# Attention scores of a fused kernel: two heads by two query halves in the four quarters of TensorE's array

## The chip, the cores and the metric

One core of a Trainium2 chip. The metric is the device time of one execution in microseconds (us). Three executions of the kernel before took 350.13, 350.32 and 350.92 us; the median is 350.32.

## The reference, cut to what matters

Three stages follow each other: an attention with a window and sinks, a mixture of attention experts, and a gated layer that mixes tokens. The change touches the first alone.

```python
# q, k, v: 2 batches x 8 heads x 768 positions x 64, float32
scores = scale * np.matmul(q, k.transpose(0, 1, 3, 2))
is_sink = pos[None, :] < 4
rel = pos[:, None] - pos[None, :]
in_window = (rel >= 0) & (rel < 128)
scores = np.where(is_sink | in_window, scores, -1e9)
a = softmax(scores)
attn_out = np.matmul(a, v)
```

## The kernel before, in words

The 16 heads are taken as 8 pairs; the two heads of a pair lie in partitions 0 to 63 and 64 to 127 of the query and key buffers. The 768 queries of a head are 6 tiles of 128 (T = 6, tile t). A query can see 128 keys back and the 4 sinks, so the keys are laid out in blocks of 132: 4 sinks, then 128 keys. For tile t > 0, `score_tile` (L1297) computes, for each of the two heads, 128 queries by 260 columns (WIN): 128 keys of the block before, 4 sinks, 128 keys of the tile's own block. For t = 0 it is 132 columns (BLK). Each head's product goes to a PSUM bank of its own; two tiles, u = 0 and u = 1, use banks 0, 1 and 2, 3.

On VectorE `select_tile` (L866) then copies, where a triangular mask says so, the own block's columns (132 to 259) over those of the block before (0 to 127). After that, each query's 128 window keys and the 4 sinks stand in columns 0 to 131. `mask_tile` (L875) scales, masks and takes the extreme of each row, into Pa, with one instruction for each head. ScalarE's `exp_tile` (L570) takes the exponential with its sums. TensorE's `turn_group` (L1316) transposes two tiles of both heads at a time; ScalarE (L585) and VectorE (L902) copy them out of PSUM, and `weigh_keys` (L1338) multiplies them with the values (L1356) and, once for a pair, with the sinks' values (L1365).

The steps are groups of two tiles, three to a pair, 24 in all. The order on each engine is written out by hand. On TensorE, after a start in which weight products (`fuse`, L1469) stand between score groups, step i runs `score_tile(i + 2, 0)`, `turn_group(i)`, `score_tile(i + 2, 1)`, `weigh_keys(i - 1)` and, at the end of a pair, `turn_sinks` (L1334). The waits that bear on the change:

- `score_tile` waits until VectorE has masked the tile before the last (`masked`), whose banks it overwrites; at t = 0 also for the pair's queries and keys.
- VectorE's `select_tile` and, at t = 0, `mask_tile` wait for `scored`, raised by the tile's last product.
- Once for a pair GpSimd gathers the exponentials of the sinks (L449) and adds to the sums (L458); VectorE takes the reciprocal (L920), placed between the selection and the masks of a tile; TensorE turns the sinks (L1334), VectorE copies them (L911, after the group's own copy L902), and `weigh_keys` of the pair's last group waits for that. The inverses also travel to memory and back in two DMAs on SP's queue (L346, L351), and GpSimd scales the pair's result with them (L465, L467).
- GpSimd's order in one pass: steps of the next pair's values (L427, after the values' DMA), high and low part of an x of the pair before (L472, L474), weight strips (L434, L437), gathered sinks (L449), sums (L458), scaling (L465).
- The first projection of the next stage (L1287) waits for the first six weight strips.

Of the kernel before, what the change touches and what calls it, by code (L numbers as in the profile page):

```python
# [24 lines left out]
P = 128  # L25
B, H, S, D = 2, 8, 768, 64
# [97 lines left out]
def fused_attention_experts_gated(nc, qT, kT, v, vsink, w_b, w_oT, w_in, g_ln, w_sgT, b_sg, w_out, out):  # L124
    ctx = ExitStack()
    with ctx:
        def sb(name, shape, dt=F32, stack=ctx):
            return stack.enter_context(nc.sbuf_tensor(name, shape, dt))
# [52 lines left out]
        with ExitStack() as st:  # L181
# [8 lines left out]
            kd = [sb(f"kd{s}", [P, KEXT], F32, st) for s in range(2)]  # L190
# [8 lines left out]
            qd = [sb(f"qd{s}", [P, S], F32, st) for s in range(2)]  # L199
# [45 lines left out]
        banks = ctx.enter_context(nc.psum_tensor("banks", [P, 8, BANK], F32))  # L245
# [1036 lines left out]
        def _(pe):  # L1282
# [10 lines left out]
            def wait(name, n):  # L1293
                if n > 0:
                    pe.wait_ge(s_[name], n)

            def score_tile(i, u):  # L1297

                p, g = divmod(i, GROUPS)
                s, t = p % 2, 2 * g + u  # L1300
                if t == 0:
                    pe.wait_ge(qk_in[s], 32 * (p // 2 + 1))
                wait("masked", 2 * (T * p + t) - 2)
                c, w = (SINK, BLK) if t == 0 else ((t - 1) * BLK + SINK, WIN)
                for h in range(2):
                    half = slice(h * D, (h + 1) * D)
                    last = nc.tensor.matmul(banks[:, 2 * u + h, 0:w], qd[s][half, t * P:(t + 1) * P], kd[s][half, c:c + w],  # L1307
                                            start=True, stop=True)
                last.then_inc(s_["scored"], 1)

            def score_group(i):

                score_tile(i, 0)
                score_tile(i, 1)
# [252 lines left out]
            for i in range(FIRST_STEADY, STEPS):  # L1567
                if i + 2 < STEPS:
                    score_tile(i + 2, 0)
                if i == STEPS - 1:  # L1570
                    project("k", 0, 0, "masked", 2 * T * PAIRS)
                turn_group(i)
                if i + 2 < STEPS:
                    score_tile(i + 2, 1)
                weigh_keys(i - 1)
                if i % GROUPS == GROUPS - 1:
                    turn_sinks(i // GROUPS)
# [193 lines left out]
```

## Time and profile before

| | |
|---|---|
| Median of three executions | 350.32 us |
| The profiled execution: its own time | 350.17 us |
| The profiled execution: span of the core | 347.9 us |
| TensorE matmul busy | 338.9 us, 97% of the span |
| TensorE weight load busy | 285.7 us, 82% |
| VectorE busy | 185.4 us, 53% |
| ScalarE busy | 163.4 us, 47% |
| GpSimd busy | 120.6 us, 35% |
| Score matmuls, L1307 | 192 records, 30.5 us busy |

In the profile PE is TensorE's matmul side and PEld its weight loads, DVE is VectorE, ACT ScalarE, POOL GpSimd and SP SyncE, which issues the DMAs. One float32 product of L1307 shows up as two matmul records and two weight loads. Matmul records overlap: their ends are modelled and include the way through the array, so the distance from one start to the next says what an instruction takes up, not its duration. Lines are those of the kernel before.

### The profile page before, as it was taken

The page shows a single profiled execution, that of the slowest core. Times are in us where ns is not written, and L with a number is a line of the kernel's source. Part 1 is how long each engine was busy: PE and PEld are TensorE (multiplying, and loading weights), DVE is VectorE, ACT ScalarE, POOL GpSimd, SP SyncE. Part 2 cuts the span into 40 slices and gives each one's busy share as a digit, 9 for nine tenths or more (in the row PEclk, how much of TensorE's full clock was granted, in tenths as well). Part 3 has the DMA queues.
Part 4 walks back from the last instruction along what each step waited for, and adds up shares of the span by engine and source line. Part 5 has one row for each costly group of instructions (what it writes and reads, how often), then busy time and mean ns, then how long its engine had stood idle before and what let it go on. Part 6 is the DMA issues. An engine that isn't in the chain of part 4 may idle for free.

```text
span 347.9 us, 7109 instructions
## 1 busy us (share of the span) xinstructions
PE 338.9 (97%) x2640; PEld 285.7 (82%) x2640; DVE 185.4 (53%) x587; ACT 163.4 (47%) x464; POOL 120.6 (35%) x142
## 2 busy tenths in 40 slices
PE   7898999999999999999999999999999999999996
PEld 3576666666798898799988888999988889999886
DVE  2993677777334665846175665975578000355000
ACT  3864588877415556546355575541144115111111
POOL 5581677974806035410001478680022000000000
PEclk9999999999999999999999999999999999999999
DMA  8750665564231100000000133320000210000111
GB/s 286 275 177 7 213 220 197 194 219 150 71 106 33 32 1 2 2 1 2 2 0 2 32 95 90 105 62 0 2 0 4 88 60 30 2 1 0 49 74 60
DMA packets 13809, 25.64 MB, mean 74 GB/s; under 512 B 1648, under 2 KB 6096, under 8 KB 13776
## 3 DMA queue, kind: packets, MB, share of 16 engines
q1 hardware_dynamic: 13776, 25.20, 22.1%
q8 instruction: 21, 0.34, 0.4%
q14 instruction: 12, 0.10, 0.1%
HBM read 22.00 MB, written 3.19 MB: 72 GB/s over the span
## 4 chain that ended last, share of the span: by engine, by line
PE 95%; ACT 2%; DVE 1%; issue 1%; DVEq 0%; ACTq 0%
PE banks L1518 14%; PE banks L1287 13%; PE banks L1288 13%; PE banks L1289 13%; PE banks L1307 7%; PE banks L1356 6%; PE banks L1444 6%; PE banks L1416 6%; PE banks L1399 6%; PE banks L1469 3%; PE banks L1325 3%; PE banks L1365 2%; PE banks L1540 1%; ACT Pa L576 1%; PE banks L1425 1%; PE banks L1334 1%
## 5 line engine op out<-in xcount | busy, mean ns | idle before, releaser
L576 ACT ACTIVATE Pa<-Pa,NMa 128x132 f32<-128x132 f32 x96 | 37.6, 395 | 7.5 <-DVE NMa L888 7.0
L665 ACT ACTIVATE Pb<-Pb,NM 128x128 f32<-128x128 f32 (+5 forms) x48 | 31.7, 661 | 19.0 <-DVE NM L1033 19.0
L1144 DVE SCALAR_TENSOR_TENSOR G<-banks,g_col,b_row 128x384 f32<-128x384 f32 x16 | 9.9, 618 | 51.2 <-PE banks L1518 50.5
L1033 DVE CUSTOM_DVE_ANT_0 Pb<-banks,causal 128x128 f32<-128x128 f32 (+5 forms) x48 | 27.7, 621 | 14.9 <-PE banks L1399 14.8
L1518 PE MATMUL banks<-w_sgL,vnH 128*128 128x384 f32 x96 | 32.4, 338 | 0.0
L1307 PE MATMUL banks<-kd,qd 64*128 64x260 f32 (+1 forms) x192 | 30.5, 407 | 1.4 <-DVE NMa L888 1.0
L714 ACT ACTIVATE gH<-G 128x384 fp32r<-128x384 f32 x16 | 8.4, 525 | 43.0 <-DVE G L1147 43.0
L888 DVE CUSTOM_DVE_ANT_0 Pa<-banks,win 128x132 f32<-128x132 f32 x96 | 23.8, 290 | 8.4 <-PE banks L1307 7.6
L518 POOL TENSOR_TENSOR yS<-RI,gate_w 128x768 f32<-128x768 f32 x4 | 5.9, 1479 | 53.3 <-DVE RI L1056 53.3
L1416 PE MATMUL banks<-ident,Pb 128*128 128x128 f32 x168 | 23.2, 276 | 0.0
L1307 PEld LDWEIGHTS banks<-kd,qd 64*128 64x128 f32 x192 | 14.5, 185 | 10.3 <-issue 4.4
L872 DVE COPY_PREDICATED banks<-own,banks 128x256 f32<-128x256 int32 x40 | 16.9, 426 | 10.7 <-PE banks L1307 10.5
L1287 PE MATMUL banks<-xH,wbH 128*128 128x384 f32 x64 | 22.5, 352 | 0.0
L720 ACT ACTIVATE O<-banks 128x512 f32<-128x512 f32 x11 | 6.6, 597 | 32.4 <-PE banks L1289 32.4
L1289 PE MATMUL banks<-xH,wbL 128*128 128x384 f32 x64 | 21.7, 339 | 0.0
L1288 PE MATMUL banks<-xL,wbH 128*128 128x384 f32 x64 | 21.7, 338 | 0.0
L1416 PEld LDWEIGHTS banks<-ident,Pb 128*128 128x128 f32 x168 | 18.9, 141 | 3.3 <-issue 2.3
L1518 PE MATMUL banks<-w_sgH_first,vnH 128*128 128x384 f32 x64 | 21.5, 336 | 0.0
L1518 PE MATMUL banks<-w_sgH_first,vnL 128*128 128x384 f32 x64 | 21.5, 335 | 0.0
L1356 PE MATMUL banks<-PTa,va 128*64 128x128 f32 x192 | 18.5, 284 | 2.5 <-DVE PS L911 1.4
L902 DVE TENSOR_TENSOR PTm<-banks,before 128x512 f32<-128x512 f32 (+1 forms) x24 | 14.3, 597 | 10.4 <-ACT PTa L585 10.4
L1288 PE MATMUL banks<-w_outL,gH 128*128 128x512 f32 (+1 forms) x52 | 19.5, 375 | 0.0
(177 smaller groups left out, 930.5 us busy)
## 6 DMA issues: line engine op xcount, KB each, us to landing
kd<-in_kT SPq DMA_DIRECT2D x8, 396.0 KB, 4.4
qd<-in_qT SPq DMA_DIRECT2D x8, 384.0 KB, 5.3
va<-in_v SPq DMA_DIRECT2D x8, 384.0 KB, 3.7
R<-inverses SPq DMA_DIRECT2D x16, 192.0 KB, 3.3
out<-O SPq DMA_DIRECT2D x11, 256.0 KB, 2.0
raw<-in_w_sgT SPq DMA_DIRECT2D x9, 256.0 KB, 2.7
w_in_raw<-in_w_in SPq DMA_DIRECT2D x2, 1024.0 KB, 8.7
raw<-in_w_b SPq DMA_DIRECT2D x8, 193.0 KB, 3.4
```

Of the source, the lines that this page charges most:

```text
L576: nc.scalar.activation(Pa[s][:, h, t, 0:BLK], Pa[s][:, h, t, 0:BLK], ACT.Exp, bias=NMa[:, s, h, t:t + 1], scale=-1.0, accum_out=RSa[:, s, ...
L665: nc.scalar.activation(Pb[e][t][:, :], Pb[e][t][:, :], ACT.Exp, bias=NM[:, e, t:t + 1], scale=-1.0, accum_out=RS[:, 2 * duo + e, t:t + 1]) ...
L888: nc.vector.tensor_tensor_reduce(out=Pa[s][:, h, t, 0:BLK], in0=banks[:, 2 * u + h, 0:BLK], in1=m[:, :], scale=-SCALE, scalar=3.0e38, op0= ...
L1033: nc.vector.tensor_tensor_reduce(out=o, in0=i0, in1=m, scale=-SCALE, scalar=3.0e38, op0=ALU.add, op1=ALU.min, accum_out=NM[:, e, t:t + 1]) ...
L1287: nc.tensor.matmul(out, aH, bH, start=(n == 0), stop=False)
L1288: nc.tensor.matmul(out, aH, bL, start=False, stop=False)
L1289: last = nc.tensor.matmul(out, aL, bH, start=False, stop=(n == k - 1))
L1307: last = nc.tensor.matmul(banks[:, 2 * u + h, 0:w], qd[s][half, t * P:(t + 1) * P], kd[s][half, c:c + w], start=True, stop=True)
L1356: last = nc.tensor.matmul(banks[h * D:(h + 1) * D, A_SUM + t // G3, at], dva[s][:, h, t - 1, :] if step else va[s][:, h, t, :], PTm[:, t - ...
L1399: last = nc.tensor.matmul(banks[:, bank, 0:cols], a[half, t * P:(t + 1) * P], x[half, i * cols:(i + 1) * cols], start=(part == 0), stop=(p ...
L1416: last = nc.tensor.transpose(banks[:, TURN_BANKS[e], (i - first_block) * P:(i - first_block + 1) * P], Pb[e][t][:, j * P:(j + 1) * P], ide ...
L1518: last = nc.tensor.matmul(banks[:, MIX_BANK + i % 2, 0:HALF], a[:, s, c], x, start=(s == 0 and n == 0), stop=(s == T - 1 and n == 2))
```

## The change

For tiles with t > 0, from the third group on (i >= 2), each head's product is split in two: queries 0 to 63 of the tile over columns 0 to 195, and queries 64 to 127 over columns 64 to 259. Queries of the first half see no key of their own block beyond its 64th, those of the second half none of the first 64 keys of the block before, so these columns are not computed. The first half's results go to PSUM partitions 0 to 63, the second half's to 64 to 127 of the same bank. Each product now has 64 rows (one head) and 64 stationary columns (one half), over 196 moving columns. What is not computed keeps what the bank held; the selection doesn't read it or overwrites it. The order of issue is head 0 first half, head 0 second half, head 1 first half, head 1 second half; the last raises `scored` as before. The first two groups and all tiles with t = 0 are computed whole, as before.

```diff
                 c, w = (SINK, BLK) if t == 0 else ((t - 1) * BLK + SINK, WIN)
+                whole = t == 0 or i < 2
                 for h in range(2):
                     half = slice(h * D, (h + 1) * D)
-                    last = nc.tensor.matmul(banks[:, 2 * u + h, 0:w], qd[s][half, t * P:(t + 1) * P], kd[s][half, c:c + w],
-                                            start=True, stop=True)
+                    for f in range(1 if whole else 2):
+                        rows, at = (slice(0, P), slice(0, w)) if whole else (slice(f * D, (f + 1) * D), slice(f * D, f * D + w - D))
+                        last = nc.tensor.matmul(banks[rows, 2 * u + h, at], qd[s][half, t * P + rows.start:t * P + rows.stop],
+                                                kd[s][half, c + at.start:c + at.stop], start=True, stop=True)
                 last.then_inc(s_["scored"], 1)
```

## Rows read from the trace of the kernel before

**Rows 1.** The page: busy us, share, instructions; then tenths in 40 slices.
```profile
PE 338.9 (97%) x2640; PEld 285.7 (82%) x2640; DVE 185.4 (53%) x587; ACT 163.4 (47%) x464; POOL 120.6 (35%) x142
...
PE   7898999999999999999999999999999999999996
...
PEclk9999999999999999999999999999999999999999
```

**Rows 2.** The page: the chain that ended last, share of the span by line.
```profile
PE banks L1518 14%; PE banks L1287 13%; PE banks L1288 13%; PE banks L1289 13%; PE banks L1307 7%; PE banks L1356 6%; PE banks L1444 6%; PE banks L1416 6%; PE banks L1399 6%; PE banks L1469 3%; PE banks L1325 3%; PE banks L1365 2%; PE banks L1540 1%; ACT Pa L576 1%; PE banks L1425 1%; PE banks L1334 1%
```

**Rows 3.** Groups by line, forms kept apart: count, busy us, mean ns, idle before.
```profile
L1307 PE MATMUL banks<-kd,qd 64*128 64x260 f32 x160 | 27.1, 423 | 1.0 <-DVE NMa L888 1.0
```

**Rows 4.** Windows, one pair: stretch, its us, busy us (instructions), PEclk, DMA, GB/s.
```profile
76.28:85.59 9.31, 9.31 (x107) 6.18 (x106) 6.85 (x37) 7.24 (x28) 5.25 (x7) 1.00 0.56 185
```

**Rows 5.** Timeline of TensorE, 79.6 to 83 us: start, us, engine, line, operation.
```profile
79.60 0.89 PE L1365 MATMUL banks<-PS,vs 32*64 32x128 f32 x24
...
81.43 0.71 PE L1307 MATMUL banks<-kd,qd 64*128 64x260 f32 x4
82.07 0.66 PE L1356 MATMUL banks<-PTa,va 128*64 128x128 f32 x8
82.56 0.39 PE L1356 MATMUL banks<-PTm,dva 128*64 128x128 f32 x4
```

**Rows 6.** The same in slices of 0.1 us, weight loads (PEld) and matmuls.
```profile
81.54 0.19 PEld L1307 LDWEIGHTS banks<-kd,qd 64*128 64x128 f32 x2
...
81.75 0.39 PE L1307 MATMUL banks<-kd,qd 64*128 64x260 f32 x2
...
82.07 0.14 PEld L1356 LDWEIGHTS banks<-PTa,va 128*64 128x64 f32 x2 [0.34 <-issue]
...
82.07 0.20 PEld L1356 LDWEIGHTS banks<-PTa,va 128*64 128x64 f32 x4 [0.34 <-issue]
```

**Rows 7.** Timeline of TensorE at the start of the kernel.
```profile
11.54 1.03 PE L1307 MATMUL banks<-kd,qd 64*128 64x132 f32 x8 [0.33 <-DMA qd<-in_qT]
13.49 0.63 PE L1325 MATMUL banks<-ident,Pa 128*128 128x128 f32 x4 [0.92 <-ACT PTa L585]
...
23.53 1.15 PE L1307 MATMUL banks<-kd,qd 64*128 64x260 f32 x8
24.61 1.20 PE L1469 MATMUL banks<-w_inH,woH 128*128 128x512 f32 x4
```

**Rows 8.** Timeline of GpSimd, 47 to 57 us.
```profile
47.13 1.82 POOL L465 TENSOR_TENSOR xU<-xU,R 128x768 f32<-128x768 f32 x1 [0.97 <-DMA R<-inverses]
49.65 1.54 POOL L427 TENSOR_TENSOR dva<-va 128x640 f32<-128x640 f32 x1 [0.70 <-DMA vs<-in_vsink]
...
55.59 0.38 POOL L449 TENSOR_SCALAR sinks<-Pa 128x24 f32<-128x24 f32 x2
56.05 0.20 POOL L458 TENSOR_SCALAR RIa<-RSa 128x12 f32<-128x12 f32 x1
```

**Rows 9.** Timeline of VectorE, 56 to 59 us.
```profile
56.29 0.23 DVE L920 RECIPROCAL sinks<-RIa 128x12 f32<-128x12 f32 x1
...
56.81 0.08 DVE L888 DVE_READ_ACCUMULATOR2_ANT NMa<- 128x1 f32 x1
...
58.43 0.28 DVE L911 COPY PS<-banks 128x128 f32<-128x128 f32 x1
```

**Rows 10.** Timeline of TensorE: tile 14, tile 28 and the pair's last weighing.
```profile
36.33 0.71 PE L1307 MATMUL banks<-kd,qd 64*128 64x260 f32 x4
...
57.66 0.71 PE L1307 MATMUL banks<-kd,qd 64*128 64x260 f32 x4
...
59.52 0.44 PE L1356 MATMUL banks<-PTa,va 128*64 128x128 f32 x4
```

**Rows 11.** Timelines of GpSimd and TensorE at the end of the stage.
```profile
88.91 0.87 POOL L437 TENSOR_TENSOR wbL<-raw,wbH 128x386 fp32r<-128x386 f32 x1
...
91.74 0.44 PE L1287 MATMUL banks<-xH,wbH 128*128 128x384 f32 x1
```

## The prediction

> **What bounds the kernel now.** I read the page's busy shares and slices first. TensorE is busy 338.9 of 347.9 us and its granted clock reads 9 in every slice, the full 2.4 GHz level, so nothing is to be had from the clock [rows 1]. The chain that ended last is TensorE almost throughout, and the score matmuls of L1307 carry 7% of it, some 24 us; the wide ones are 160 records, two for each of 80 products [rows 2, 3]. So a shorter score tile can be worth something only where TensorE waits for no one. The windows say where that is: in the steady part of the first attention, from 36.3 us to about 88 us, one pair of heads takes 9.31 us (76.28 to 85.59), TensorE is busy for all of it, VectorE for 6.85 and ScalarE for 7.24 [rows 4]. With 0.75 us less TensorE work in a pair, both still have over 1.3 us to spare.
>
> **What a score tile costs.** The timeline of one tile, cut into fine slices, gives the parts. The tile starts at 81.43 and the next kind of matmul at 82.07: 0.64 us [rows 5]. Its weight loads come in two twos, the second at 81.54, and its matmul records in two twos, the second at 81.75 [rows 6]. Each float32 product is thus two passes, and the two heads (64 rows each) run side by side: load 0.11, first pass 0.21 to 0.22 (81.54 to 81.75), second pass the same, and 0.10 until the next kind of tiling starts. 260 columns in 0.217 are 0.83 ns a column; the 128-column products of L1356 confirm it: eight records, two side by side, take 0.49 (82.07 to 82.56), which is a load of 0.055 and four passes of 0.109 [rows 5].
>
> **The same in quarters.** 196 columns make a pass of 0.164 us. The load is of 64 columns: in L1356, whose products also have 64, two loads end after 0.14 and four after 0.20, so the second two follow 0.06 behind [rows 6]; I take 0.055. The change of tiling stays at 0.10 (the same before and after L1356 and L1365). If all four quarters run side by side: 0.055 + 2 x 0.164 + 0.10 = 0.48, and with four issues instead of two 0.49. That is **0.15 us less per tile**. That four can run at once is not in the trace in just this form. Bounds: at best four at once, at worst one after another, 0.055 + 4 x 0.164 + 0.10 = 0.81. Nearest rows: L1356 has two column halves over the same rows at once, L1307 two row halves at once, and L1365 (four products of 32 rows, two in each column half) runs 24 records in 0.89 us, tail included; 24 passes of 0.109 in a row would be 2.6 us [rows 5]. Rows and columns are both shared out there. I take four at once. The doubled number of loads and matmuls (eight each) costs nothing beside that: L1365 issues 24 in the same kind of stretch.
>
> Two quarters of one head share their rows. In the tile before, the second pass's weights are loaded from 81.54, while the first pass streams over the same rows until 81.75, and L1356 starts two products over all rows together [rows 5, 6]. The Trainium skill's page TensorE: Matmul & The Clock Gate (Part 3, What overlaps and what doesn't) says that a weight load overlaps running matmuls only where their row group differs. By that rule the two quarters of a head would go one after the other, and the change would cost time (third rival); the trace speaks against the rule here.
>
> **How many tiles, and where the gain stays.** Tiles with t = 0 and the first four stay whole: 37 of 48 change. Number them in order of issue, six to a pair.
> - Tiles 4, 5 and 7, before 12.5 us: nothing. What comes next waits for others: the query load at 11.54, ScalarE's copy at 13.49 [rows 7]. That cover would have to vanish for them to count.
> - Tiles 8, 9 and 10, 11 stand in twos between the weight products. Such a two takes 1.08 (23.53 to 24.61) [rows 7] and would take 0.055 + 4 x 0.164 + 0.10 = 0.81: 0.26 each, **0.5 us** together. What follows them (products, copies, sink turn) is one chain from TensorE, so all of it moves. Low end 0, if a weight split comes late.
> - Tiles 14 to 47, from 36.33 on [rows 10], are 34, five of them with t = 0: 29 x 0.15 = **4.35 us**.
> - VectorE's selection and masks read the same columns as before, with unchanged shapes: 0. Each reader waits for the same one signal on the last product.
>
> **What is late next.** TensorE being shortened, GpSimd's order of work does not move with it. In the third and fourth pair GpSimd runs without a break from 49.65, where the value load lands, through the steps of values, the high and low part of an x and a weight strip, to the gathered sinks at 55.59 and the sums at 56.05 to 56.25 [rows 8]. VectorE's reciprocal at 56.29 waits for that, and stands ahead of the masks of tile 26, which end at 56.89; tile 28 (at 57.66) needs their bank [rows 9, 10]. The slack was 0.77. Between 36.33 and 57.66 lie 12 quartered tiles, 1.8 us. GpSimd's stretch hangs on the inverses of the pair before, with only two quartered tiles ahead of them (0.3). So, counted from the same start, the masks end at 56.59 and tile 28 starts at 56.63 rather than 55.86: 0.77 lost. Then VectorE runs tile 27, the values' copy and the sinks' copy back to back; that last one, at 58.43 for 0.28, comes 0.35 sooner, ending at 58.36. The weighing matmuls, at 59.52 before, would want 59.52 - 2.1 + 0.77 = 58.19 and start at 58.4 [rows 9, 10]. **Loss in that pair: 1.0 us.** The next pair has no strip ahead of the sinks, and from then on GpSimd waits for ScalarE's exponentials there; I put no further loss. At the end of the stage the weight strip needed for the first projection is ready at 89.78, the projection starts at 91.74 [rows 11]: 1.96 us of slack, and the loads and sinks ahead of it come earlier along with TensorE. After that TensorE's slices read 9 until the last [rows 1], so the lead is carried to the end.
>
> Sum: 0.5 + 4.35 - 1.0 = 3.85 us less. The profiled execution took 350.17 us, 2.3 more than its span, and gives 346.3; the median of the runs shown is 0.15 higher: **346.5 us**.
>
> **The rivals.**
> - No lag behind GpSimd: the transfers come sooner by the whole lead and GpSimd with them. For it: it was idle before several transfers (0.97 at 47.13, 0.70 at 49.65) [rows 8]. Against: from 49.65 on it has no gap to give. 4.85 less: 345.5.
> - A larger lag: the inverses and the loads keep their landing times, the next pair loses up to 1 us as well, and the early 0.5 is swallowed. 348.0.
> - Slower: the quarters of one array go one after another. Place: each quartered score tile; price 0.81 against 0.64, 0.17 x 29 = 4.9, and 0.39 more for each of the two early twos: 5.7 in all, 356. It decides from three passes in a row: 0.055 + 3 x 0.164 + 0.10 = 0.65 is as long as now. Against: L1356 and L1365 [rows 5]. The Trainium skill's rule above would bring this about for the two quarters of a head.
> - No change: passes of one product issued in an order that leaves three in a row, 0.65 a tile: 350.3. Against: the interleaved twos of rows 6.
> - That a narrower product is not shorter (the change does not do what it says) is as good as excluded: 0.109 at 128 columns, 0.217 at 260 [rows 5, 6].
>
> **How the numbers follow.** Forecast 0.60, no lag 0.15, larger lag 0.08, three in a row 0.06, one after another 0.11. The measurement tells 0.2% (0.7 us) from no change. Faster is the first three, 0.83; same 0.06; slower 0.11. The range takes in the first three, with 0.01 us on the quarter tile either way (0.3 in all): 345.1 to 348.6.
>
> **What would show it.** Each steady score tile from its start to the next kind 0.48 to 0.49, with four matmul records within some 0.03 us; pairs of 8.56 us late in the stage; a wait of TensorE near 56 us for VectorE's mask or sinks copy, with GpSimd without a gap before it; the first projection about 3.8 us sooner than 91.74, and the distance from there to the end unchanged. Wrong, if the four records of a pass start 0.16 us apart, if the pair stays above 9 us with TensorE idle in it, or if a wait appears behind 95 us.

## The result, and the profile after

The changed kernel takes 348.82 us (median of 6 executions, 346.86 to 349.69) against 350.42 for the kernel before in the same comparison: ratio 0.9936, 95% interval 0.9916 to 0.9955. That is 1.6 us less at the median. Two more comparisons of the same kernel, below, gave ratios of 0.9962 and 0.9940. The profiled execution was the fastest of its six: 346.86 us, span 344.7, so 3.3 us below the profiled one of before. This difference between one trace and the median needs an explanation of its own.

From the page: span and busy shares, granted clock, and the chain that ended last, to be set beside [rows 1, 2].

```profile
span 344.7 us, 7405 instructions
...
PE 334.3 (97%) x2788; PEld 282.2 (82%) x2788; DVE 186.5 (54%) x587; ACT 162.5 (47%) x464; POOL 122.8 (36%) x142
...
PEclk9999999999999999999999999999999999999999
...
PE 89%; DVE 4%; DMA 2%; POOL 2%; issue 1%; ACT 1%; SPq 1%; DVEq 0%; POOLq 0%; ACTq 0%
```

The last of these lines read as follows on the page of the kernel before:

```profile
PE 95%; ACT 2%; DVE 1%; issue 1%; DVEq 0%; ACTq 0%
```

TensorE still bounds the kernel, but less exclusively: DMA and POOL now stand in the chain. In the groups by line, the quartered products (L1310 now) are these; [rows 3] has their counterpart of 27.1 us, for 40 tiles where these are 37.

```profile
L1310 PE MATMUL banks<-kd,qd 64*64 64x196 f32 x296 | 20.3, 351 | 0.1
```

One score tile late in the stage, from TensorE's timeline, with fine slices of it for the first pass and for the weight loads:

```profile
82.66 0.56 PE L1310 MATMUL banks<-kd,qd 64*64 64x196 f32 x8
83.16 0.66 PE L1328 MATMUL banks<-ident,Pa 128*128 128x128 f32 x4
...
82.66 0.40 PE L1310 MATMUL banks<-kd,qd 64*64 64x196 f32 x4
...
82.66 0.15 PEld L1310 LDWEIGHTS banks<-kd,qd 64*64 64x64 f32 x4
...
82.66 0.21 PEld L1310 LDWEIGHTS banks<-kd,qd 64*64 64x64 f32 x8
```

Start of the tile to the next kind of matmul is now 0.49 to 0.50 us (0.64 before, [rows 5]). Four matmul records stand in the first slice, within 0.40 us from the first start to the last end, where a single one is put at 0.38: they start within some 0.02 us of each other. Four loads end within 0.15 us and all eight within 0.21, so the second pass's weights are in place 0.06 behind the first's. Four quarters go side by side, in two passes. One steady pair, in the windows (columns as in [rows 4]):

```profile
73.83:82.41 8.58, 8.58 (x128) 5.72 (x126) 6.67 (x34) 7.13 (x30) 4.74 (x8) 1.00 0.60 192
```

8.58 us instead of 9.31, all of it TensorE. Where TensorE is not alone, the timeline shows new waits:

```profile
51.32 0.50 PE L1310 MATMUL banks<-kd,qd 64*128 64x132 f32 x4 [0.33 <-DMA qd<-in_qT]
...
56.44 0.30 PE L1337 MATMUL banks<-ident,sinks 128*128 128x128 f32 x1 [0.58 <-DVE sinks L920]
56.72 0.56 PE L1310 MATMUL banks<-kd,qd 64*64 64x196 f32 x8
...
58.51 0.44 PE L1359 MATMUL banks<-PTa,va 128*64 128x128 f32 x4
...
88.52 0.44 PE L1287 MATMUL banks<-xH,wbH 128*128 128x384 f32 x1
```

GpSimd's timeline ahead of the wait at 56.44, with the tasks of [rows 8]:

```profile
49.42 1.54 POOL L427 TENSOR_TENSOR dva<-va 128x640 f32<-128x640 f32 x1 [0.56 <-DMA vs<-in_vsink]
50.93 0.84 POOL L472 TENSOR_SCALAR xH<-xU 128x768 fp32r<-128x768 f32 x1
51.85 1.82 POOL L474 TENSOR_TENSOR xL<-xU,xH 128x768 fp32r<-128x768 f32 x1
53.62 0.83 POOL L434 TENSOR_TENSOR wbH<-raw,ones 128x386 fp32r<-128x386 f32 x1
54.53 0.87 POOL L437 TENSOR_TENSOR wbL<-raw,wbH 128x386 fp32r<-128x386 f32 x1
55.37 0.38 POOL L449 TENSOR_SCALAR sinks<-Pa 128x24 f32<-128x24 f32 x2
55.83 0.20 POOL L458 TENSOR_SCALAR RIa<-RSa 128x12 f32<-128x12 f32 x1
```

It has no gap from 49.42 on, and came only 0.2 us sooner than before, while TensorE was over 1 us ahead.

The first projection starts at 88.52 instead of 91.74 [rows 11]: 3.22 us sooner. From there to the end of the span it is 256.15 us, before 256.21. This holds in every trace below (256.15 to 256.50). So all that follows is decided before the first projection, and I use two measures: first weight product (L1469 before, L1472 now) to first projection, and the sink turns, once a pair, between them. Both are read from TensorE's timelines, in us; the last column is when the first weight product starts. The step to the eighth sink turn, which takes in the first projection, is left out.

```
                 product to   between sink turns, pairs 1 to 7           product
                 projection                                              starts
before             77.87      9.65  9.31  9.31  9.31  9.31  9.31         13.87
after              74.79      9.36  8.58  9.77  8.81  8.58  8.58         13.73
again (same)       75.45      9.36  9.98  9.28  8.81  8.58  8.58         14.29
look3 (same)       75.42      9.37  9.10  9.15  9.77  8.58  8.58         14.09
look4 (same)       76.58      9.38  8.86  9.80  9.45  9.04  8.58         16.97
by_halves          74.06      9.36  8.93  8.92  8.81  8.58  8.58         14.74
late_only          76.32      9.37  9.92  8.82  8.58  8.58  9.35         14.11
full_width         76.91      9.57  9.11  9.31  9.13  9.18  9.11         17.28
strips_early       74.62      9.37  8.98  8.81  8.58  8.62  8.77         14.43
sinks_first        74.41      9.37  8.70  9.01  9.00  8.82  8.58         13.58
all_orders         74.22      9.37  8.58  8.91  8.73  8.82  8.58         16.85
keys_first         79.07      9.36 11.14 11.43  8.58  8.58  8.74         16.85
before_strips      78.18      9.75  9.31  9.31  9.31  9.31  9.31         13.86
before_orders      77.91      9.65  9.31  9.31  9.31  9.31  9.31         13.83
```

The reader is to see that the 9.31 of the old kernel is the same in every pair, while the 8.58 of the new one is a floor that some pairs miss, not the same ones each time.

### The profile page after: what moved, and what is told of

It reads as the page before. It is cut to its first block, busy times and chain, and to the rows that moved or that the text cites. A ratio compares the mean times of both kernels' runs of the same rounds, so it can differ in the third digit from the quotient of the medians.

```text
span 344.7 us, 7405 instructions
## 1 busy us (share of the span) xinstructions
PE 334.3 (97%) x2788; PEld 282.2 (82%) x2788; DVE 186.5 (54%) x587; ACT 162.5 (47%) x464; POOL 122.8 (36%) x142
## 4 chain that ended last, share of the span: by engine, by line
PE 89%; DVE 4%; DMA 2%; POOL 2%; issue 1%; ACT 1%; SPq 1%; DVEq 0%; POOLq 0%; ACTq 0%
PE banks L1521 15%; PE banks L1287 13%; PE banks L1288 13%; PE banks L1289 13%; PE banks L1447 6%; PE banks L1419 6%; PE banks L1402 6%; PE banks L1359 5%; PE banks L1310 4%; PE banks L1472 3%; PE banks L1328 2%; PE banks L1368 1%; DMA vs<-in_vsink 1%; PE banks L1543 1%; PE banks L1428 1%
## 5 line engine op out<-in xcount | busy, mean ns | idle before, releaser
L1310 PE MATMUL banks<-kd,qd 64*64 64x196 f32 (+2 forms) x340 | 25.7, 350 | 2.7 <-DMA qd<-in_qT 1.6
L1310 PEld LDWEIGHTS banks<-kd,qd 64*64 64x64 f32 (+1 forms) x340 | 11.0, 138 | 12.3 <-DVE NMa L888 3.9
L1287 PE MATMUL banks<-w_outH,gH 128*128 128x512 f32 (+1 forms) x52 | 19.5, 375 | 0.0
```

Source lines behind the costliest of these rows:

```text
L1287: nc.tensor.matmul(out, aH, bH, start=(n == 0), stop=False)
L1310: last = nc.tensor.matmul(banks[rows, 2 * u + h, at], qd[s][half, t * P + rows.start:t * P + rows.stop], kd[s][half, c + at.start:c + at.s ...
```

## The experiments

**The same kernel again**, for the gap between trace and median. No edit.

> The changed kernel once more. Its profiled execution was 3.3 us shorter than the profiled one of before, its median only 1.6 us. Theory A (what the matmuls give is there in every execution; some executions lose time elsewhere, by transfers that land later or by a lower granted clock, since TensorE now comes to its waits sooner): this trace again shows score tiles of 0.49 us and pairs of 8.58 us, and where its own time is above 348 us it has over 1 us more of waits on transfers or of low clock than the first. Theory B (the first profile was a lucky one of the same kernel, the mean gain is 1.6): tiles of 0.49 us too, median 348.5 to 349, and no single place of the loss.

Median 349.56 us of 12 (347.78 to 351.69), ratio 0.9962 (0.9929 to 0.9994). The profiled one took 348.20: tiles and steady pairs as in the first. Its lost time is in other places, here from TensorE's timeline:

```profile
43.20 0.50 PE L1310 MATMUL banks<-kd,qd 64*128 64x132 f32 x4 [0.63 <-DMA qd<-in_qT]
...
48.38 0.30 PE L1337 MATMUL banks<-ident,sinks 128*128 128x128 f32 x1 [0.64 <-DVE sinks L920]
```

The wait for queries is at a tile with t = 0, the one for the sinks behind GpSimd's values, which came late. In GpSimd's timeline, here and in the first trace:

```profile
41.23 1.54 POOL L427 TENSOR_TENSOR dva<-va 128x640 f32<-128x640 f32 x1 [0.90 <-DMA vs<-in_vsink]
```

```profile
39.42 1.55 POOL L427 TENSOR_TENSOR dva<-va 128x640 f32<-128x640 f32 x1
```

What the matmuls give is there each time, and different transfers take some of it back. Theory A stands in that part. Its 1 us more for a time above 348: product to projection is 0.66 longer than in the first trace, and the product itself started 0.56 later (its first eight score records took 1.65 us, 0.93 in the first trace). So A's size holds only with the start counted in.

**The same kernel twice more**, for the granted clock. No edit.

> The changed kernel a third time, unchanged, for the runs with a mean granted clock of 0.995, which the kernel before did not show in 52 executions. If waits of TensorE in the attention stage let the clock fall: about a third of the runs at 0.995, these 1 to 2 us longer than the median of the others; and where the profiled one is such a run, a stretch at the half level stands behind a wait of over 0.5 us between 43 and 60 us. If the clock falls for a reason outside this kernel: 0.995 comes in the runs of before alike.

> As look3, one more profiled execution of the unchanged changed kernel: the same expectation for its pairs and its clock.

look3: median 348.71 of 10, ratio 0.9940 (0.9916 to 0.9963). Over the three comparisons the unchanged changed kernel ran 28 times; 9 of these had a mean granted clock of 0.994 or 0.995, with a median time of 349.7, the other 19 (0.999 and above) 348.6. The kernel before showed nothing under 0.999 in the 29, 23 and 23 executions beside the experiments. None of the four profiled executions of the changed kernel had such a clock, so where it falls in this kernel was not seen; keys_first, below, shows it for a longer wait. look3 lost its time to the same two kinds of wait:

```profile
56.47 0.30 PE L1337 MATMUL banks<-ident,sinks 128*128 128x128 f32 x1 [0.25 <-DVE sinks L920]
...
61.77 0.50 PE L1310 MATMUL banks<-kd,qd 64*128 64x132 f32 x4 [0.89 <-DMA qd<-in_qT]
```

look4 took 352.09 us, and shows a third thing, at the start. Here is its timeline, and behind it that of the run again:

```profile
8.04 2.10 PE L1310 MATMUL banks<-kd,qd 64*128 64x260 f32 x8 [1.03 <-DVE NMa L888]
...
12.08 1.59 PE L1310 MATMUL banks<-kd,qd 64*64 64x196 f32 x16
```

```profile
7.90 1.15 PE L1310 MATMUL banks<-kd,qd 64*128 64x260 f32 x8 [1.03 <-DVE NMa L888]
```

The same eight records take 2.10 us or 1.15: TensorE still runs at the half level at 8 us in one, at full in the other, and in look4 the tiles at 12.08 are slow too (1.59, against 0.95 for the same 16 records in the run again). The mean clock doesn't show it: it reads 1.00 for look4. Among the four traces of this one kernel it costs 2.7 to 3.2 us (first product at 16.97 instead of 13.73 to 14.29). Four of the fourteen traces in the table have it, with the first product at 16.85 to 17.28 where the others have 13.6 to 14.7. And seven of the 75 executions of the kernel before, at 353.7 to 354.5 us, are longer by the same amount, which would be the same thing (they have no trace). It is no effect of the change, but it widens every comparison.

**The start left whole.** `whole = t == 0 or i < 7` instead of `i < 2`.

> Quarters only from tile 14 on (i from 7); tiles 4 to 11 whole as before. Prediction's terms: 0.5 us of the lead is lost, the 4.35 and the 1.0 stay: 0.5 us longer than the changed kernel, first projection near 89.0. Rival (the spread of times comes from the start of the kernel, where early quarters bring TensorE to the query load and the weight splits sooner): no longer than the changed kernel, and a narrower spread, all within 1 us.

Median 350.04 of 12 (347.54 to 352.82), ratio 0.9952 (0.9920 to 0.9984): the intervals overlap with those of the changed kernel. The trace decides: from the first product to the first sink turn it took 15.28 us, as before (15.26), against 14.75 to 14.77 in six of the nine traces with early quarters cut to 196 columns (15.01 to 15.12 in the other three). The 0.5 us of the early twos is real. The spread was no narrower, so it does not come from the early quarters. The projection came at 90.43, not near 89.0: the trace waited for queries three times, 2.0 us in all, one of these 0.9 at the start, and once 0.7 for the sinks.

**The split without the cut.**

```diff
-rows, at = ... (slice(f * D, (f + 1) * D), slice(f * D, f * D + w - D))
+rows, at = ... (slice(f * D, (f + 1) * D), slice(0, w))
```

> Quarters, but each over all 260 columns: the split alone, without the cut. Sum of the prediction: 0.055 + 2 x 0.217 + 0.10 = 0.59 us per tile instead of 0.64, 29 x 0.05 = 1.5 us and 0.1 for the early twos, and no wait near 56 us since the lead there is 0.6: 1.5 us less than before (348.8). If the cut alone carried the gain: 350.3. If the narrower weight load carried more than that: tile under 0.57.

Median 350.60 of 12, ratio 0.9991 (0.9959 to 1.0023): no gain that the times can show, where 1.5 us was expected. The profiled execution, at 352.55, had the slow start. The tile, from TensorE's timeline:

```profile
79.01 0.67 PE L1310 MATMUL banks<-kd,qd 64*64 64x260 f32 x8
79.61 0.66 PE L1328 MATMUL banks<-ident,Pa 128*128 128x128 f32 x4
```

0.60 us, between whole (0.64) and quartered (0.49). So 0.04 comes from the split, with its narrower weight load, and 0.11 from the 64 columns not streamed, 2 x 64 x 0.83 ns. The expectation had 0.59, because it left out the 0.01 that the prediction counts for four issues instead of two. Product to projection is 1.0 us shorter than before, not 1.5; pairs at 9.11 (9.31 less 5 x 0.04) are its floor, and others took up to 9.31.

**The order of the quarters.** The loop over halves put outside that over heads.

> The changed kernel with the four quarters issued in another order: both heads' first halves, then both heads' second halves. If the four run side by side whatever the order: tile 0.49 us, four matmul records within 0.03 us. If they only pair by neighbours in the order: a second group of starts 0.16 us later and a tile of 0.65 us.

One execution, 347.57 us:

```profile
82.95 0.56 PE L1310 MATMUL banks<-kd,qd 64*64 64x196 f32 x8
83.44 0.66 PE L1328 MATMUL banks<-ident,Pa 128*128 128x128 f32 x4
```

0.49 us: the order does not matter to the tile.

**Weight strips a pair sooner**, so that no strip stands ahead of the sinks in GpSimd's critical pass.

```diff
-STRIPS_OF = ((0, 1), (2,), (3,), (), (), (4,), (5, 6), (7,))
+STRIPS_OF = ((0, 1, 2), (3,), (), (), (), (4,), (5, 6), (7,))
...
                     load_keys(p + 2)
+                if p == 0:
+                    load_strip(2)
```

> The changed kernel with the weight strips 2 and 3 loaded and split one pair sooner, so that in the pair from 47 to 56 us GpSimd has no strip (1.85 us) ahead of the gathered sinks. If GpSimd's order is what delays TensorE near 56 us: the wait before the sink turn (0.58) and before the weighing (0.14) are gone, the first projection comes 0.7 to 1.0 us sooner than 88.52, and the median is 0.7 to 1.0 us below that of the changed kernel. Rival (the loads' and inverses' landing sets the pace): the same wait stands there, on a DMA, and the time is the same within 0.3.

Median 347.47 of 6 (346.52 to 350.53), ratio 0.9897 (0.9848 to 0.9947), mean clock 1.00 in all six. The wait near 56 us is gone, and a wait of 0.34 for the sinks stands at 47.55, a pair earlier, where the strip now is. By itself this trace decides little, as late_only and by_halves, with the strips unmoved, have their longer wait for the sinks near 48 us too (0.74 and 0.28). Product to projection is 0.2 shorter than in the first trace and 0.8 shorter than in again and look3. The expectation of 88.52 less 0.7 for the projection did not come (89.05), as the start was 0.7 later.

**The sinks gathered first.** In GpSimd's passes 1 to 3, ahead of the x split and strip:

```diff
+                if 1 <= p < 4:
+                    gather_sinks(p + 1)
+                    add_eps(p + 1)
                 if 1 <= p <= KT:
                     split_x(p - 1)
                 for i in STRIPS_OF[p]:
                     split_strip(i)
-                if p + 1 < PAIRS:
+                if p + 1 < PAIRS and not 1 <= p < 4:
```

> The changed kernel with GpSimd's order altered in passes 1 to 3: the sinks' gathering and the sums of the next pair stand ahead of the x split and the weight strip. If it is that order which made TensorE wait near 48 and 56 us: no wait before the sink turns of pairs 2 and 3, all pairs 8.6 us unless a transfer is late, first product to first projection near 73.8 us instead of 74.8 to 75.5, median about 1 us below the changed kernel's. Rival (the inverses' and values' transfers pace it anyhow): the waits move to the weighing matmuls (for the stepped values) and the sum stays.

Median 347.58 of 6 (346.33 to 351.35), ratio 0.9895 (0.9842 to 0.9948). GpSimd now gathers at 52.33, and no wait of TensorE for the sinks is left. Product to projection is 74.41, not 73.8. What is left is this, in TensorE's timeline:

```profile
50.96 0.50 PE L1313 MATMUL banks<-kd,qd 64*128 64x132 f32 x4 [0.36 <-DMA qd<-in_qT]
...
59.96 0.50 PE L1313 MATMUL banks<-kd,qd 64*128 64x132 f32 x4 [0.36 <-DMA qd<-in_qT]
...
68.78 0.49 PE L1313 MATMUL banks<-kd,qd 64*128 64x132 f32 x4 [0.17 <-DMA qd<-in_qT]
```

The two causes are thus apart: GpSimd's order makes the waits for the sinks, which stood in one or two pairs of every other trace with that order and 196 columns, and the queries' landing makes those at t = 0.

**Keys and queries issued before the values** on SP's queue, on top of strips_early: the two calls `load_values(p + 1)` and `load_keys(p + 2)` change places.

> strips_early with SP's order altered as well: in each pass the keys and queries of two pairs on are issued ahead of the next pair's values. If the waits for queries (0.3 to 0.7 us, at other places in each trace) are paid in the median: none of them in this trace, and the median 0.3 to 0.6 below strips_early (347.5). Rival (values land later in exchange, about 2 us, and GpSimd's steps with them): POOL idle before L427 grows to over 1 us in most pairs, waits for the stepped values or the sinks, time equal or up to 1 us longer.

Median 351.83 of 12 (349.97 to 464.79), ratio 1.0010 (0.9977 to 1.0043): the whole gain is gone. The rival's mechanism was right, but it had allowed for 1 us at most. The waits for queries went; the values' landing made GpSimd late by far more. GpSimd's step of the values in the second pair, here and in strips_early:

```profile
45.10 1.54 POOL L429 TENSOR_TENSOR dva<-va 128x640 f32<-128x640 f32 x1 [2.44 <-DMA vs<-in_vsink]
```

```profile
40.54 1.55 POOL L429 TENSOR_TENSOR dva<-va 128x640 f32<-128x640 f32 x1 [0.49 <-DMA vs<-in_vsink]
```

TensorE's timeline, and the windows over the same stretch (columns as in [rows 4]):

```profile
52.11 0.45 PE L1339 MATMUL banks<-ident,sinks 128*128 128x128 f32 x1 [2.29 <-DVE sinks L922]
52.48 0.93 PE L1312 MATMUL banks<-kd,qd 64*64 64x196 f32 x8
53.35 1.11 PE L1330 MATMUL banks<-ident,Pa 128*128 128x128 f32 x4
```

```profile
50.00:53.00 3.00, 0.89 (x9) 0.49 (x9) 1.24 (x9) 0.85 (x4) 2.76 (x6) 0.79 0.79 295
53.00:57.00 4.00, 4.00 (x36) 2.77 (x30) 3.17 (x17) 2.29 (x10) 3.34 (x4) 0.50 0.04 14
57.00:60.00 3.00, 3.00 (x44) 2.28 (x40) 0.25 (x3) 0.79 (x2) 1.40 (x1) 0.74 0.92 262
60.00:63.00 3.00, 3.00 (x44) 1.73 (x42) 2.52 (x15) 3.00 (x15) 1.96 (x4) 1.00 0.80 289
```

TensorE waited 2.29 us, and from near the end of this wait its granted clock stood at the half level (1.2 GHz) until past 58 us, nearly 7 us by the windows (0.21 x 3, 0.50 x 4 and 0.26 x 3, doubled): the tile that takes 0.49 took 0.87 (52.48 to 53.35). The two pairs cost 11.14 and 11.43 us where 8.58 would do, 5.4 lost for a wait of 2.3. All 12 runs of this kernel were at 0.995 or less. The Trainium skill's page TensorE: Matmul & The Clock Gate (Part 1) has the engine's clock drop to 1.2 GHz when it has been idle; this trace agrees, with 0.50 after the wait.

**All orders together**: strips sooner and sinks first with the edits above, and the strips' loads behind the values and keys of the pass instead of ahead of them.

```diff
+                for i in (2,) if p == 0 else STRIPS_OF[p]:
+                    load_strip(i)
                 spread_inverses(p)
-                if p + 1 < PAIRS:
-                    for i in STRIPS_OF[p + 1]:
-                        load_strip(i)
```

> The changed kernel with three orders altered: strips 2 and 3 a pair sooner, the sinks' gathering ahead of the x split in passes 1 to 3, and on SP's queue the strips behind the values and keys of a pass. If the lead is lost only to GpSimd's order and to queries that land behind other transfers: every pair from the second on takes 8.6 us, first product to first projection 73.6 to 74.0 us, granted clock 1.00 in every run, median 346.4 to 346.9. Rival (the transfers' own spread decides): a wait for a transfer remains, and the median stays at the 347.5 of strips_early and sinks_first.

Median 347.24 of 6 (345.54 to 349.53), ratio 0.9894 (0.9856 to 0.9931), clock 1.00 in all six. The profiled execution was its slowest, with the slow start (first product at 16.85); within it, product to projection is 74.22, not 73.6 to 74.0, some pairs take 8.7 to 8.9, and waits of 0.1 to 0.2 for queries are left, so the rival's remaining wait for a transfer is there. The kernel is 3.5 us below the kernel before, and its median 1.5 to 2.3 below the changed kernel's three, though the intervals overlap a little. The reordered kernels together are clearer: 13 of the 18 executions of strips_early, sinks_first and all_orders are under 348 us, and 6 of the 28 of the changed kernel. Among the three it is undecided.

**The same orders with whole tiles**, as controls: the kernel before with the edits of strips_early, and with those of all_orders.

> The kernel before (whole tiles) with the strips moved as in strips_early. If GpSimd's lag binds only once TensorE is shortened: same time as before within 0.2% (350.4 to 351). If the lag cost the old kernel too: 0.5 us or more faster, and the gain of strips_early is none of the change's.

> The kernel before (whole tiles) with the three orders of all_orders. If they only keep the lead that quarters give: the time of before within 0.2%, granted clock 1.00. If they were a gain of their own: 0.5 us or more faster than before.

350.61 us (ratio 0.9993, 0.9962 to 1.0025) and 350.58 (1.0009, 0.9981 to 1.0036): the time of before. The orders are worth nothing by themselves; they keep what the quarters earn. One of the 12 executions of before_orders had a clock of 0.994.

## Why the prediction was right or wrong

**What bounds the kernel; the tile.** Right. Four quarters at once, 0.49 us for 0.48 to 0.49, pairs of 8.58 for 8.56. The choice between the bounds went by L1356 and L1365, and by_halves confirms it for the other order of issue. The third rival (one after another) and the no-change one (three in a row) are excluded. The worst bound was not the worst, though: four passes in a row, 0.81, is the case of two quarters at a time, and four quarters strictly one after another would be eight passes, 0.055 + 8 x 0.164 + 0.10 = 1.47 a tile.

**Weight loads over the same rows.** The quarters of one head share their rows, and the second pass's loads follow 0.06 us behind the first's, while the first pass streams for 0.16. The rule of the Trainium skill's page TensorE: Matmul & The Clock Gate (Part 3, What overlaps and what doesn't), that a weight load overlaps running matmuls only where the row group differs, did not hold here.

**The early tiles.** Right: 14.77 for 15.26 is 0.5 us. In the first trace after, half of it was missing (15.01).

**GpSimd's lag.** Right in kind and in the pair, and in this trace nearly in size: 0.58 before the sink turn and 0.14 before the weighing against 1.0 forecast. Part of the lead (0.33) had already gone at 51.32, so the wait was smaller. The prediction put 0.77 of it at tile 28, behind VectorE's masks; it stood one instruction earlier, at the sink turn, which waits for the same reciprocal (L920), and tile 28 at 56.72 then had no wait of its own. sinks_first removes it by order alone, which shows the cause.

**The step that failed** is the sentence "I put no further loss", with the count of what comes late next. It had only GpSimd. The queries of a tile with t = 0 were named as a wait of the code, and taken as a wait at 11.54, but no slack was worked out for them in the steady part. They landed 0.3 to 0.9 us too late, once to three times, in the steady part of each of the four traces of the changed kernel, though not in by_halves. GpSimd's lag came in two pairs rather than one in three of the four. So these three have 75.4 to 76.6 us for the 74.0 forecast, and the first has 74.8: of its 0.8 too much, 0.25 stands ahead of the first sink turn, and 0.4 in the third and fourth steps between sink turns (9.77 and 8.81), where the forecast had 1.0 of loss and it was 1.4. This is the larger-lag rival (348.0), to which I gave 0.08, and it is what the typical execution does; its early 0.5, though, was not swallowed.

**The second omission** is the clock. "Nothing is to be had from the clock" was right, but that something could be lost was not considered: a third of the executions had a mean clock of 0.994 or 0.995 and were some 1.1 us longer. A stretch at the half level behind a wait was seen in keys_first alone. For the changed kernel the cause is open. For the waits speaks that strips_early and all_orders, which took most of them away, had no such clock in 12 runs, and that sinks_first, which kept waits of 0.36, had it in two of six. Against them speaks late_only: its trace had waits of 0.5 to 0.9, and none of its 12 runs was under 0.999.

**The number.** 346.5 was forecast, 3.8 below the median of before; the first profiled execution came to 3.3, and the medians to 1.4 to 2.0, about half. Against the 350.32 that the forecast starts from, the ratio of 0.9936 is 348.1: inside the stated range, near its upper end. The rivals and the 0.3 that the range is made of give 345.2 to 348.3, not 345.1 to 348.6. The sign holds. A sum made from one trace came near to another trace that was the fastest of its six; the distribution around it was missing.

## What to carry to other kernels

Where two halves of a product's stationary columns need different stretches of the moving operand, the product can be split. Here four products of 64 rows by 64 columns ran at once, as two of 64 by 128 had before. The split itself gave 0.04 us a tile; cutting the moving columns that a half does not need shortened each pass in proportion and gave 0.11. When the engine that bounds a kernel is shortened inside a tight schedule, work out the slack of every wait in that stage, transfers included, and not only of the one that is nearest: the lead runs into each of them in turn. A lead that is lost to order (here GpSimd's) can be had back by moving work that nobody waits for, such as weight strips, and a control with the old kernel shows that the move is no gain of its own. And a profiled execution is one draw: the first here was the fastest of its six, and showed twice the gain of the median.

## What the runs showed of the hardware that was not expected

- The clock's rise at the start differs between executions of one program: the same eight score records took 1.15 us or 2.10, and the first weight product started at 13.7 to 14.3 us or at 17.0. The mean clock read 1.00 for both.
- A wait of 2.29 us brought nearly 7 us at half clock, so that it cost 5.4 us.
- In one of 12 executions of keys_first the mean clock was 0.658 and the time 464.79 us. It was not seen again, and its cause is open.
- The same transfer order gives landing times that differ by over 1 us between executions: GpSimd's L427 in the second pair began at 39.42 without a wait for its values, and at 41.23 behind a wait for them, with transfers issued 0.4 later (35.82 and 36.21).
